# Fused attention, expert layer and gated layer: queries of the first pair split ahead of its keys, four banks for the first rows, low parts moved, no drain at the end

**Trace summary.** The page is one execution under the profiler, slowest core; times in us unless marked ns, Lnnn a source line. Parts: engine busy times, 40 slices in busy tenths (PEclk is TensorE's granted clock), DMA queues, the critical chain, the costliest instruction groups (busy, mean ns, idle before and its releaser), DMA issues.

```text
span 1019.8 us, 19365 instructions
## 1 busy us (share of the span) xinstructions
PE 960.2 (94%) x6596; PEld 844.3 (83%) x6597; DVE 655.0 (64%) x1174; ACT 525.0 (51%) x928; POOL 532.0 (52%) x404
## 2 busy tenths in 40 slices
PE   4899999999994998999999999999999999999995
PEld 4676676667763998999989889999999999999995
DVE  6888888788846233322344666888767888666662
ACT  5888878888862254544444433444334433433331
POOL 4446555554542705554337744657475665665433
PEclk9999999999995998999999999999999999999998
DMA  4132312313423434446555133112233121222201
GB/s 168 44 117 81 122 74 85 134 69 127 174 71 132 130 117 142 168 170 220 215 203 206 62 121 124 63 62 74 83 116 132 63 90 66 94 93 66 90 1 62
DMA packets 36242, 112.98 MB, mean 111 GB/s; under 512 B 6631, under 2 KB 20732, under 8 KB 32220
## 3 DMA queue, kind: packets, MB, share of 16 engines
q1 hardware_dynamic: 26172, 77.48, 21.6%
q0 software_dynamic: 4832, 28.71, 8.0%
q10 hardware_dynamic: 5184, 6.10, 1.7%
HBM read 97.56 MB, written 14.72 MB: 110 GB/s over the span
## 4 chain that ended last, share of the span: by engine, by line
PE 57%; POOL 4%; issue 3%; DMA 2%; DVE 2%; ACTq 1%; ACT 1%; SPq 0%; POOLq 0%; DVEq 0%
PE bank L1060 14%; PE bank L1061 14%; PE bank L1062 14%; PE bank L1215 5%; PE bank L1213 5%; PE bank L1214 5%; POOL weights_lo L1532 2%; PE bank L1129 1%; DMA weights_raw<-in_w 1%; POOL tile_sums L1607 1%; DMA next_window_tokens<-ordered_tokens 1%; DVE weights_lo L1364 1%; POOL out L1632 0%; ACTq L990 0%; DMA rows<-token_rows,ordered_token 0%
## 5 line engine op out<-in xcount | busy, mean ns | idle before, releaser
L1060 PE MATMUL bank<-tile_hi,chunk_hi 128*128 128x384 f32 x504 | 171.0, 339 | 1.2 <-DVE a_sb L1429 0.7
L1062 PE MATMUL bank<-tile_hi,chunk_lo 128*128 128x384 f32 x504 | 170.6, 338 | 0.0
L1061 PE MATMUL bank<-tile_lo,chunk_hi 128*128 128x384 f32 x504 | 170.5, 338 | 0.0
L288 POOL TENSOR_TENSOR qk_lo<-raw_qk,qk_hi 128x704 fp32r<-128x704 f32 (+2 forms) x45 | 74.8, 1662 | 115.0 <-ACT qk_hi L544 115.0
L630 DVE TENSOR_REDUCE negmax_tau<-scores 128x1 f32<-128x576 f32 x144 | 104.6, 755 | 37.3 <-PE scores L373 36.1
L1388 DVE SCALAR_TENSOR_TENSOR h_lo<-bank,h_hi 128x270 fp32r<-128x270 f32 (+1 forms) x72 | 31.8, 453 | 148.6 <-ACT h_hi L1284 148.6
L523 ACT ACTIVATE exp<-scores,negmax_tau 128x576 f32<-128x576 f32 x144 | 102.9, 745 | 42.7 <-DVE negmax_tau L630 42.5
L1618 POOL TENSOR_TENSOR chunk_sums<-chunk_raw 128x512 f32<-128x512 f32 x36 | 64.7, 1796 | 93.2 <-DVE chunk_lo L1383 78.8
L650 DVE SCALAR_TENSOR_TENSOR probs<-scores,thresh,exp 128x576 f32<-128x576 f32 x128 | 100.1, 815 | 8.4 <-DVE thresh L637 3.1
L1313 ACT COPY product<-bank 128x384 f32<-128x384 f32 x72 | 34.6, 481 | 134.4 <-PE bank L1062 134.4
L1060 PEld LDWEIGHTS bank<-tile_hi,chunk_hi 128*128 128x128 f32 x504 | 94.6, 188 | 3.6 <-issue 1.0
(11 more groups left out here) (213 smaller groups left out, 2547.0 us busy)
## 6 DMA issues: line engine op xcount, KB each, us to landing
chunk_raw<-in_w SPq DMA_DIRECT2D x36, 768.0 KB, 4.3
weights_raw<-in_w SPq DMA_DIRECT2D x8, 2048.0 KB, 8.3
weights_raw<-in_w POOLq DMA_DIRECT2D x8, 2048.0 KB, 7.7
raw_qk<-in_qk SPq DMA_DIRECT2D x15, 1040.0 KB, 5.4
values<-in_vg SPq DMA_DIRECT2D x16, 392.0 KB, 3.1
tile_y<-ordered_yT SPq DMA_DIRECT2D x3, 1536.0 KB, 6.7
token_rows<-work SPq DMA_DIRECT2D x16, 256.0 KB, 2.3
ordered_yT<-y ACTq DMA_DIRECT2D x7, 540.0 KB
```

The lines of the kernel that those rows point to most:

```text
L288: nc.gpsimd.tensor_tensor(lo[b][:, c0:c1], raw[b][:, c0:c1], hi[b][:, c0:c1].bitcast(F32), ALU.subtract).then_inc(s_split, 1)
L1060: nc.tensor.matmul(out, wh, ah, start=first, stop=False)
L1061: nc.tensor.matmul(out, wh, al, start=False, stop=False)
L1062: return nc.tensor.matmul(out, wl, ah, start=False, stop=last)
```

**Timings so far.**

- measured, median of three: 1020.02 us
- the profiled execution's own time, its span: 1021.5 us, 1019.8 us
- TensorE busy: 960.2 us (94%)
- VectorE, ScalarE, GpSimd busy: 655.0, 525.0, 532.0 us
- TensorE busy of 30 to 330 us (attention, routing): 279.09 of 300 us
- TensorE busy of 345 to 560 us (windows): 204.35 of 215 us
- TensorE busy of 560 to 580 us (last window's first half): 18.06 of 20 us
- TensorE busy of 596 to 1012 us (gated layer): 412.35 of 416 us
- longest stretch of TensorE idle for "issue" among the windows: 4.45 us from 381.96 us
- last indirect store issued by GpSimd: 1012.11 to 1013.08 us; such stores land 3.0 us after their issue (median)

**Reference program.**

```python
# attention: q, k, v are (4, 8, 576, 64)
scores = scale * np.matmul(q, k.transpose(0, 1, 3, 2))
thresh = np.max(scores, axis=-1, keepdims=True) - tau
scores = np.where(scores >= thresh, scores, -1000000000.0)
attn = softmax(scores)                      # with + 1e-09 under the division
x = np.matmul(attn, v)                      # then as (2304, 512)
...
# top-1 experts: 8 experts, w1[e] (512, 1024), w2[e] (1024, 512)
expert_idx = np.argmax(x @ w_gate, axis=1)
out[mask] = gate_w[mask, None] * (np.maximum(x[mask] @ w1[e], 0.0) @ w2[e])
...
# gated layer: w_a, w_b (512, 1536), w_out (1536, 512)
return ((x @ w_a) * (x @ w_b) @ w_out).astype(np.float32)
```

**Change tried.** The first pair is no longer scaled in a pass of its own: ScalarE scales the queries while it casts them, VectorE scales them again while it subtracts, and the order is first queries, keys, second queries. GpSimd's cast of the rules waits until these three low parts are made. In the expert layer the first window's four slices have a bank each and are all transposed without a wait for low parts; every window waits for the low part of each slice ahead of its first use. VectorE's low parts of the next expert's weights move behind those of the next rows, and in the last window units of the first tile are spread out: three among the groups of h, four behind them. The last block ends without GpSimd's drain.

```diff
+FIRST_ORDER, LOADED_BY = (0, 2, 1), (0, 2, 1)
...
                         pool.wait_ge(s_stage, 16)
+                        pool.wait_ge(s_split1, 3)
                         nc.gpsimd.tensor_copy(rules[:, :], x_tok[:, 0:R_COLS]).then_inc(s_rules, 1)
...
-                        for k, n in enumerate((2, 0, 1)):
-                            if n == 2:
-                                act.wait_ge(s_first[1], 16)
-                            else:
-                                act.wait_ge(s_scaled1, k)
+                        for n in FIRST_ORDER:
+                            act.wait_ge(s_first[LOADED_BY[n]], 16)
                             c0, c1 = SPLITS[n]
-                            nc.scalar.copy(hi[0][:, c0:c1], raw[0][:, c0:c1]).then_inc(s_hi1, 1)
+                            nc.scalar.activation(hi[0][:, c0:c1], raw[0][:, c0:c1], ACT.Copy,
+                                                 scale=1.0 if n == 2 else SCALE).then_inc(s_hi1, 1)
...
-                        dve.wait_ge(s_first[0], 16)
-                        nc.vector.tensor_scalar(raw[0][:, 0:Q1], raw[0][:, 0:Q1], SCALE, None,
-                                                ALU.mult).then_inc(s_scaled1, 1)
-                        dve.wait_ge(s_first[2], 16)
-                        nc.vector.tensor_scalar(raw[0][:, Q1:KEYS], raw[0][:, Q1:KEYS], SCALE, None,
-                                                ALU.mult).then_inc(s_scaled1, 1)
-                        dve.wait_ge(s_scaled1, 2)
-                        for k, n in enumerate((2, 0, 1)):
+                        for k, n in enumerate(FIRST_ORDER):
                             dve.wait_ge(s_hi1, k + 1)
                             c0, c1 = SPLITS[n]
-                            nc.vector.tensor_tensor(lo[0][:, c0:c1], raw[0][:, c0:c1], hi[0][:, c0:c1].bitcast(F32),
-                                                    ALU.subtract).then_inc(s_split1, 1)
+                            nc.vector.scalar_tensor_tensor(lo[0][:, c0:c1], raw[0][:, c0:c1], 1.0 if n == 2 else SCALE,
+                                                           hi[0][:, c0:c1].bitcast(F32), ALU.mult,
+                                                           ALU.subtract).then_inc(s_split1, 1)
...
+        def first_piece(c):
+            return isinstance(c, int) and c == 0
+
+        def x_bank(c, k):
+
+            return (x_ps[0], x_ps[1], y_ps[1], y_ps[2])[k] if first_piece(c) else x_ps[k % 2]
...
-        with nc.Block() as block:
+        with nc.Block(no_gpsimd_drain=True) as block:
...
                         for k in ks:
-                            pe.wait_ge(s_xl, c * KD + k - 1)
+                            if not first_piece(c):
+                                pe.wait_ge(s_xl, c * KD + k - 1)
...
-                    pe.wait_ge(s_xl, c * KD + KD)
                     for f in range(KF):
...
                         for k in range(KD):
+                            if f == 0:
+                                pe.wait_ge(s_xl, c * KD + k + 1)
...
-                transposes(0, (0, 1))
-                transposes(0, (2, 3))
+                transposes(0, (0, 1, 2, 3))
...
 # ScalarE, window()
-                        if final and f:
-                            tile_hi_unit(0, f - 1)
+                        if final and f in (2, 4, 6):
+                            tile_hi_unit(0, f // 2 - 1)
                     x_hi(c + 1, (0, 1))
+                    if final:
+                        tile_hi_unit(0, 3)
+                        tile_hi_unit(0, 4)
...
                         if final and d < KD - 1:
+                            if d < 2:
+                                tile_hi_unit(0, 5 + d)
...
 # VectorE, window()
-                        if last and f in (6, 7):
-                            split_lo(e + 1, f - 6, 0)
-                        if final and f:
-                            tile_lo_unit(0, f - 1)
+                        if final and f in (2, 4, 6):
+                            tile_lo_unit(0, f // 2 - 1)
                     x_lo(c + 1, (0, 1))
+                    if last:
+                        split_lo(e + 1, 0, 0)
+                        split_lo(e + 1, 1, 0)
+                    if final:
+                        tile_lo_unit(0, 3)
+                        tile_lo_unit(0, 4)
+                    x_lo(c + 1, (2, 3))
                     if last:
                         split_lo(e + 1, 2, 0)
                         split_lo(e + 1, 3, 0)
-                    x_lo(c + 1, (2, 3))
                     if final:
+                        tile_lo_unit(0, 5)
+                        tile_lo_unit(0, 6)
                         for k in range(4):
                             chunk_lo(0, k)
```

**Effect.** Run time went down by 0.94%.

The changed kernel took 1010.63 us (median of four runs, 1009.87 to 1011.32) against 1020.44 us for the kernel before on the same chip: 9.8 us less, a ratio of 0.9906 with a 95% interval of 0.9889 to 0.9924. The forecast was 1012.4 us.

What follows compares the result with a forecast made beforehand. TensorE was taken to bound the kernel almost everywhere, busy 960.2 of 1019.8 us. Gains of 1.4 + 2.2 + 4 + 1 = 8.6 us, less 1 us for new waits, gave 1012.4 us, range 1007.5 to 1016.5.

Steps and rivals of the forecast that it cites:

- the end: After the last landing: some 4.7 us follow it, share of the drain unknown; leaving the drain out put at 1 us.
- the low parts: Expert layer, 405 to 690 us: of 7.0 us TensorE idles for low parts, 4 go, some 2 in the last window.
- the start: Before the first scores: no scalings in front, low parts ready near 7.8 us, so first scores 1.4 us earlier.
- new waits: Allowance for waits the change adds: 1 us taken off the summed gain of 8.6 us.
- The first rows: First expert window: four banks and a wait per slice start the first matmul near 326.8 instead of 329.02, 2.2 us.
- The way to a slower kernel: Expert windows: three more waits each bring idle stretches like 4.45 us twice more, half clock behind: 1025 us; slower, chance 0.03.

**Why the prediction came close, and which steps missed.**

The forecast was 1012.4 us in a range of 1007.5 to 1016.5, and the time was 1010.63 us. That the total held is in part luck: the end was missed by 3.6 us, and the step on the low parts missed the other way. By the moments at which both traces reach the same instruction, the forecast's 7.6 us became 11.6: 3.6 more at the end, 0.9 more at the start, 1.0 that had been taken off for new waits, and 1.5 less for the low parts. By the medians the gain is 9.8 us, as the execution profiled before was above its median (1021.5 against 1020.44 us) and the one profiled after was the fastest of four.

**Main cause.** The largest single piece of the 9.8 us is the end. With GpSimd's drain left out of the last block alone, the kernel took 1016.0 us beside 1021.46, 5.5 us less. In its trace the span ends 3.1 us after the last store's issue starts, and with the drain it is 7.7 us: 4.6 us. The second is the last window of the expert layer, 3.6 us less (1017.86 us) when only the units of work that split the gated layer's first tile were spread out there. The new order of the first window's rows gave 2.8 us (1018.69) and the new start 2.1 us (1019.34) alone. The kernel is TensorE's nearly all the way, and each piece is a place where TensorE stood or where nothing ran.

**The end was mis-sized.** The step was: some 4.7 us follow the last landing, no row says how much is the drain, so 1 us. It measured 4.6 us in the traces. The rows gave the bound, and the forecast took its low end. For 4.8 us ahead of the end no engine was busy and no DMA moved a byte; that alone could not tell the drain from what every execution does at its end, but with the drain left out only 0.2 to 0.9 us of such idle time remain.

**The start was right in kind and a little small.** The step was: no scaling in front, low parts ready near 7.8 us, 1.4 us. The first scores came at 7.56 instead of 9.35, 1.8 us. The forecast put the low parts at the old pace of 2.72 us for their 2080 columns; they took 2.52, scaling included. By the place matmul that opens the expert layer 2.3 us are gained, but the other 0.5 us are no more than scatter: from the first scores to that matmul it took 308.1 to 308.2 us in the four profiles with the new start and 308.2 to 308.8 in the four with the old one.

**The first rows were right.** The step was 2.2 us from four banks and a wait for each slice. From the place matmul that opens the expert layer to the first expert matmul it took 8.80 us alone and 8.75 in the whole change, against 10.98 before.

**The low parts were half wrong.** The step was: of 7.0 us that TensorE stood for low parts, 4 go, some 2 of them in the last window and 2 in the windows before. The last window gave more. From its first h_hi, the high part of h that ScalarE casts, to the first product of the gated layer it took 28.6 to 28.9 us in all four profiles with the units spread out, against 32.15 before, so 3.2 to 3.5 us. TensorE was busy 29.6 of 32.1 us there, idle in two waits of 1.3 and 1.2 us; with the units spread out alone it was busy 28.9 of 28.9. The cause is the order of two queues: ScalarE stood 3.42 us for a tile sum of GpSimd that h doesn't need, with the last high part of h behind it, and VectorE had one unit of the tile ahead of the last low part of h and one ahead of x_lo, the low parts of the next rows. How much each of the two gives was not measured. In the four profiles with the old order the same stretch took 30.9, 32.2, 33.6 and 35.4 us, with the granted clock at 1.00, 1.00, 0.95 and 0.90: behind these waits the clock fell to the 1.2 GHz level in two of the four. So the new order also saves, in some executions, a slower clock. Counted from TensorE's first matmul of the last window, the stretch was 36.4 us before, 33.2 with the units spread out alone, and 34.6 and 33.7 in the two profiles of the whole change: there the move of the weights' low parts took 0.5 to 1.4 us back.

The other windows gave nothing. From the first expert matmul to TensorE's first matmul of the last window it was 229.0 us before, 228.3 and 229.5 in the two profiles of the whole change, and 229.2 with the move of the weights' low parts undone. Moving them behind the rows took away the waits for x_lo, the low parts of the rows, but ScalarE's wait for the next weights rose from 18.7 to 31.8 us, and TensorE's wait for h_lo, the low parts of h, from 3.8 to 6.2 us; with the move undone and all else kept they were 20.4 and 3.9 us, and the kernel took 1008.28 instead of 1009.39 us. SyncE loads the lower weights only when VectorE has split the last ones, the next window's tokens come behind that load in the same queue, GpSimd gathers by these tokens before it splits, and only then loads the upper weights. VectorE's low parts did not only stand in front of TensorE: they release this chain. The move's own loss of 1.1 us lies within the measurement's uncertainty; that it is no gain of 2 us is fairly sure.

**The way to a slower kernel did not come.** It was: three more waits in each window open gaps like the one of 4.45 us, with matmuls at half the clock behind it, and the kernel takes 1025 us. No new gap of that kind came with the three waits: with the new first rows alone, and in the whole change with the move undone, TensorE had no other wait above 1.4 us among the windows. The one new long wait of the whole change, 2.45 us with the clock at 0.51 behind it, ended with a low part of h and went with the move. The one long gap without a visible cause, 4.45 us before, was 5.6 and 5.8 us in the two profiles of the whole change, and 4.0 to 4.7 us in all others, that without the move among them. What fills it, and why the move should lengthen it by about 1 us, stays open.

**What doesn't add up.** By the traces' marks the four useful parts alone are 2.2 + 2.2 + 3.2 + 4.6 = 12.2 us (start, first rows, last window, end), and the kernel with just these four has a span of 1007.8 us, 12.0 below before. By the medians they are 14.0 us, and that kernel is 11.2 us below. Each median's difference is uncertain by 1 to 2 us, so the two sums do not contradict each other; the marks scatter less, but each is of one execution.

**What to carry to other kernels.**

When nothing is busy and no byte moves at the end of a span, ask what the program does on leaving, and test it alone: here one argument was worth 4.6 of 4.8 us. No run here shows when a kernel needs that drain. Work that prepares a later stage must not stand in an in-order queue ahead of work that feeds the bottleneck, above all if it waits for a third engine; look for waits of a minor engine (3.42 us here) directly in front of what TensorE needs. Before moving an operation later because a wait is seen behind it, follow what its completion releases: loads that hang on it come later too.

**What the runs showed of the hardware.**

- GpSimd's drain at the end of the last block: from the start of the last store's issue to the end of the span 7.7 or 7.8 us with it (four profiles) and 3.1 or 3.2 us without (four profiles).
- A scaled cast took as long as a plain one: 1.60 us for 704 and 864 columns, scaled in part, against 1.59. A scaled subtraction was no slower than a plain one of the same columns a microsecond: 2.52 us for 2080 columns by scalar_tensor_tensor, 1.21 us for 1024 by tensor_tensor.
- The granted clock fell to the 1.2 GHz level behind a wait of TensorE of 2.45 us (0.51 over 529.7 to 533.0 us in the kernel after). Behind two waits of 1.2 us with 0.7 us of work between them it fell in the kernel without the drain (0.54 over 578.7 to 581.0 us), and behind two of 1.3 and 1.2 us in the kernel before it did not.
- VectorE's subtraction of 1024 columns took 1.21 us when GpSimd was quiet and up to 4.15 us when it began while GpSimd ran the same kind of subtraction. The kernel before, timelines of GpSimd and VectorE:

```profile
505.35 9.47 POOL L1532 TENSOR_TENSOR weights_lo<-weights_raw,weights_hi 128x1024 fp32r<-128x1024 f32 x4
511.76 4.15 DVE L1364 TENSOR_TENSOR weights_lo<-weights_raw,weights_hi 128x1024 fp32r<-128x1024 f32 x1
515.84 0.42 DVE L1388 SCALAR_TENSOR_TENSOR h_lo<-bank,h_hi 128x270 fp32r<-128x270 f32 x1
516.19 1.21 DVE L1364 TENSOR_TENSOR weights_lo<-weights_raw,weights_hi 128x1024 fp32r<-128x1024 f32 x1
```

The slow one ended at 515.91, 1.09 us behind GpSimd's last at 514.82. All five of VectorE's subtractions of this shape that began during such a run of GpSimd (1.73 to 4.15 us long) ended 1.08 to 1.10 us behind the run's end, so each got next to nowhere until GpSimd was through. The "GPSIMD Engine Reference" page of the Trainium skill, section 1, says that GpSimd shares its SBUF interfaces with VectorE and contends with instructions that have two SBUF inputs; the trace agrees, with 4.15 against 1.21 us.
